# Six additions of weights in DRAM at other places, and a later split of one stage's mixed tiles

### What is the reference?

```python
# attention: queries attend to keys of the same cluster
q_assign = argmax(einsum('bhsd,hcd->bhsc', q_n, c_n)); k_assign = ...   # B, H, S, D = 2, 8, 768, 64; 16 clusters
scores = where(q_assign == k_assign, scale * q @ k.T, -1e9)
x = softmax(scores) @ v                    # reshaped to 1536 tokens x 512
# first block of layers: d_model 512, d_ff 1024
x = ((x @ w1) * (x @ w2) @ w3) @ w_out
# second: d_model 512, d_ff 2048
h = x @ w_in
g = h * clip(h + 3, 0, 6) / 6
out = g @ w_out                            # everything float32
```

### Which lines change?

Before, the first half's sums take four, two and two additions of 512 KB, and the second half's the same; after, each half takes one of 2 MB and two of 1 MB, six in all. For h = 0 they stand in the first wide stage's step 6 and in the first down product's steps 7 and 13 (before: down steps 6, 8, 10, 12 and the second wide stage's steps 1 and 3); for h = 1 in the second down product's steps 7 and 13 and in the third wide stage's step 2 (before: second wide stage's steps 4 to 7, second down product's steps 3 and 9). The copies are 32 of 256 KB, three per block in the first wide stage and two per block in the second; the copy of `wq[0]` (k = 4) is gone, and the third and fourth wide stages load that quarter from `wq`, with a DMA of its own. ScalarE and VectorE split the mixed x tiles of the fourth wide stage behind the next step's `relu` and `hardswish` of the third wide stage, where they stood at the end of the step.

```diff
-SMALL_COPIES = [(k, 0, 2 * part, 2) for k in (0, 1, 2, 4) for part in range(4)][:14]
-LARGE_COPIES = [(4, 0, 4, 4), (3, 0, 0, 4), (3, 0, 4, 4)] + [(k, 1, 4 * part, 4) for k in range(4) for part in range(2)]
-COPIES, ADDS = (16 * 17, 16 * 8), (16 * 4, 16 * 2, 16 * 2)
+COPY_PIECES = [[(k, h, 2 * part) for k in range(4) for part in range(4)] for h in range(2)]
...
@@ load_next (SyncE)
+                        if kind == "wide" and half:
+                            sp.dma_start(into[:, 0, :], w_sum[3, 0, of % STEPS]).then_inc(s_stage[1][n % 2], 16)
+                            sp.dma_start(into[:, 1, :], wq[0, 0, of % STEPS]).then_inc(s_stage[1][n % 2], 16)
+                            continue
                         if kind == "wide":
-                            source = w_sum[3:5, 0, of % STEPS] if half else wq[2:4, 0, of % STEPS]
+                            source = wq[2:4, 0, of % STEPS]
...
+            def copy_pieces(h, first, last):
+                for k, _, f in COPY_PIECES[h][first:last]:
+                    sp.dma_start(w_sum[k, h, f:f + 2], wq[(1, 2, 2, 3)[k], h, f:f + 2]).then_inc(s_copied[h], 16)
...
                 f = n - (WIDE_FIRST[0] + 2)
-                if f < STEPS - 1:
-                    copy_piece(*SMALL_COPIES[2 * f])
-                    copy_piece(*SMALL_COPIES[2 * f + 1])
-                if n == WIDE_FIRST[1] + 1:
-                    for i, piece in enumerate(LARGE_COPIES):
-                        sp.wait_ge(s_down, i + 1)
-                        copy_piece(*piece)
+                if f < 6:
+                    copy_pieces(0, 3 * f, 3 * f + 3)
+                f = n - (WIDE_FIRST[1] + 2)
+                if 0 <= f < STEPS:
+                    copy_pieces(1, 2 * f, 2 * f + 2)
...
@@ GpSimd
+            def add_sums(h, k):
+                if k:
+                    pool.wait_ge(s_added[h], 16 * k)
+                else:
+                    pool.wait_ge(s_copied[h], 16 * len(COPY_PIECES[h]))
+                into, source = ((slice(0, 2), wq[0:2, h]), (2, w_sum[0, h]), (3, w_sum[2, h]))[k]
+                nc.gpsimd.dma_start(w_sum[into, h], source, accum_op=ALU.add, max_dma_last_dim=8192).then_inc(s_added[h], 16)
...
-                    if q == 1 and f == 1:
-                        add_second(0)
-                    if q == 1 and f == 3:
-                        add_third(0)
-                    if q == 1 and f >= 4:
-                        add_first(1, f - 4)
+                    if q == 0 and f == STEPS - 2:
+                        add_sums(0, 0)
+                    if q == 2 and f == 2:
+                        add_sums(1, 2)
...
-                    if q == 0 and i in (6, 8, 10, 12):
-                        add_first(0, i // 2 - 3)
-                    if q == 1 and i == 3:
-                        add_second(1)
-                    if q == 1 and i == 9:
-                        add_third(1)
+                    if i in (7, 13):
+                        add_sums(q, i // 13 + 1 - q)
...
@@ ScalarE (VectorE the same with mix_low)
+                    if q == 2 and f:
+                        mix_high(3, "wide", f - 1)
...
-                    if q < 3:
+                    if q < 2:
                         mix_high(q + 1, "wide", f)
...
                 if q == 2:
+                    mix_high(3, "wide", STEPS - 1)
```

More of the change, by code:

```diff
@@ L366, in program @@
         kept = nc.dram_tensor("kept", (2, 3, P, 2 * QUAD), F32, kind="Internal").ap()
-        w_sum = nc.dram_tensor("w_sum", (5, 2, STEPS, P, QUAD), F32, kind="Internal").ap()
+        w_sum = nc.dram_tensor("w_sum", (4, 2, STEPS, P, QUAD), F32, kind="Internal").ap()
         recip_rows = nc.dram_tensor("recip_rows", (2, 2 * HALF), F32, kind="Internal").ap()
@@ L406, in program @@
         s_copied, s_sum_in = [sem(f"w_sum_copied{h}") for h in range(2)], [sem(f"sum_in{i}_in") for i in range(2)]
-        s_added = [[sem(f"w_sum_added{h}{k}") for k in range(3)] for h in range(2)]
+        s_added = [sem(f"w_sum_added{h}") for h in range(2)]
         s_gsum, s_take, s_take_act, s_merge = [sem(f"gated_sums_ready{f}") for f in range(STEPS)], sem("out_parts_by_dve"), sem("out_parts_by_act"), sem("out_parts_merged")
@@ L456, in sums_ready, with stage_loads @@
             return 2 * g + 2 if g < LATE else LATE + g + 1
-        def stage_loads(n):
-            return 16 * (GATE0 // SETS + (n - GATE0) // 2 + 1)
+        def stage_loads(n, half):
+            twice = [k for k in (*range(WIDE_FIRST[2], WIDE_FIRST[2] + STEPS), *range(WIDE_FIRST[3], WIDE_FIRST[3] + STEPS))
+                     if half and k <= n and k % 2 == n % 2]
+            return 16 * (GATE0 // SETS + (n - GATE0) // 2 + 1 + len(twice))
         def wait_block_free(eng, n, half):
@@ L515, in load_next @@
                                  w_sum[0:3, 0, of % STEPS].rearrange("k p c -> p k c")).then_inc(s_sum_in[of % 2], 16)
-            def copy_piece(k, h, first, tiles):
-                at = slice(first, first + tiles)
-                sp.dma_start(w_sum[k, h, at], wq[(1, 2, 2, 3, 0)[k], h, at]).then_inc(s_copied[h], 16)
+            def copy_pieces(h, first, last):
+                for k, _, f in COPY_PIECES[h][first:last]:
+                    sp.dma_start(w_sum[k, h, f:f + 2], wq[(1, 2, 2, 3)[k], h, f:f + 2]).then_inc(s_copied[h], 16)
             def load_wo(*tiles):
@@ L618, in _ @@
                 if n == WIDE_FIRST[2]:
-                    for k in range(3):
-                        sp.wait_ge(s_added[0][k], ADDS[k])
+                    sp.wait_ge(s_added[0], 48)
                 if n == OUT_FIRST[0]:
-                    for k in range(3):
-                        sp.wait_ge(s_added[1][k], ADDS[k])
+                    sp.wait_ge(s_added[1], 48)
                 if n == OUT_FIRST[1] + 3:
@@ L736, in weight_sums @@
                 raw = stage[n % 2]
-                pool.wait_ge(s_stage[0][n % 2], stage_loads(n))
-                pool.wait_ge(s_stage[1][n % 2], stage_loads(n))
+                pool.wait_ge(s_stage[0][n % 2], stage_loads(n, 0))
+                pool.wait_ge(s_stage[1][n % 2], stage_loads(n, 1))
                 if g == 0:
@@ L1051, in block_high_next @@
                 cols = A22 if half and WIDE_FIRST[0] <= n < WIDE_FIRST[2] else halves[half]
-                act.wait_ge(s_stage[half][n % 2], stage_loads(n))
+                act.wait_ge(s_stage[half][n % 2], stage_loads(n, half))
                 nc.scalar.copy(b_hi[n % 2][:, cols], stage[n % 2][:, cols]).then_inc(s_hi[half], 1)
@@ L1587, in _ @@
                         hardswish(g - 1, 21)
+                    if q == 2 and f:
+                        mix_low(3, "wide", f - 1)
                     if wide and q < 2:
@@ L1616, in _ @@
                 if q == 2:
+                    mix_low(3, "wide", STEPS - 1)
                     for i in range(OUT_EARLY):
```

### What did one profiled run look like?

How to read it: one execution, slowest core, us unless ns; L and a number is a source line. 1 busy time by engine, 2 the same in 40 slices (tenths; PEclk the granted TensorE clock), 3 DMA queues, 4 the chain that set the end, 5 groups by cost and what they waited for, 6 DMA issues and landing times.

```text
span 734.3 us, 12636 instructions
## 1 busy us (share of the span) xinstructions
PE 705.7 (96%) x4451; PEld 625.0 (85%) x4451; DVE 543.8 (74%) x774; ACT 405.6 (55%) x786; POOL 395.0 (54%) x411
## 2 busy tenths in 40 slices
PE   8999999999999999999898999599999999999998
PEld 6787667767767768999897989599999999999998
DVE  6238878878778885778875995957899478876684
ACT  6226656556566674454353443356676488775541
POOL 5953634534443657997858984826674246542000
PEclk9999999999999999999899999999999999999999
DMA  8637747746655304443666544616643569999413
GB/s 294 182 105 210 174 105 172 165 117 157 157 142 123 91 17 140 158 144 116 187 161 141 119 85 117 148 44 171 165 116 92 175 179 223 184 244 229 141 29 129
DMA packets 68813, 107.37 MB, mean 146 GB/s; under 512 B 15360, under 2 KB 47616, under 8 KB 67328
## 3 DMA queue, kind: packets, MB, share of 16 engines
q1 hardware_dynamic: 51072, 80.80, 38.5%
q0 software_dynamic: 9472, 21.00, 15.6%
q10 hardware_dynamic: 8208, 4.77, 2.3%
HBM read 68.71 MB, written 22.59 MB: 124 GB/s over the span
## 4 chain that ended last, share of the span: by engine, by line
PE 58%; POOL 11%; DVE 10%; issue 8%; DMA 8%; ACT 3%; SPq 1%; ACTq 0%; POOLq 0%; DVEq 0%
PE ps L1663 10%; PE ps L1665 10%; PE ps L1664 10%; PE ps L1789 8%; PE ps L1775 8%; PE ps L1763 5%; PE ps L1765 4%; DMA w_sum<-in_wq 3%; DMA sum_in<-w_sum 3%; POOL b_lo L731 2%; DVE pair L1521 2%; POOL mix L778 2%; DVE g_lo L1527 2%; DVE part L1502 2%; POOL f_lo L809 1%
## 5 line engine op out<-in xcount | busy, mean ns | idle before, releaser
L731 POOL TENSOR_TENSOR b_lo<-stage,b_hi 128x512 fp32r<-128x512 f32 x66 | 88.3, 1338 | 81.3 <-ACT b_hi L1053 81.3
L1381 DVE TENSOR_REDUCE neg_max<-ps 128x1 f32<-128x768 f32 x96 | 91.2, 951 | 23.2 <-PE ps L1765 23.0
L958 ACT ACTIVATE probs<-ps,neg_max 128x768 f32<-128x768 f32 x96 | 86.7, 903 | 31.8 <-DVE neg_max L1381 31.1
L1663 PE MATMUL ps<-b_hi,o_hi 128*128 128x256 f32 x336 | 95.3, 284 | 0.9 <-DVE o_lo L1539 0.9
L1665 PE MATMUL ps<-b_hi,o_lo 128*128 128x256 f32 x336 | 95.0, 283 | 0.0
L1664 PE MATMUL ps<-b_lo,o_hi 128*128 128x256 f32 x336 | 95.0, 283 | 0.0
L1775 PEld LDWEIGHTS ps<-ident,probs 128*128 128x128 f32 x576 | 65.2, 140 | 17.7 <-issue 8.3
L1775 PE MATMUL ps<-ident,probs 128*128 128x128 f32 x576 | 78.1, 276 | 0.0
L1452 DVE COPY probs_t<-ps 128x512 f32<-128x512 f32 x96 | 64.0, 682 | 16.7 <-PE ps L1775 16.3
L1502 DVE TENSOR_TENSOR part<-part,ps 128x384 f32<-128x384 f32 x96 | 52.3, 547 | 27.5 <-PE ps L1665 18.7
L1539 DVE TENSOR_TENSOR o_lo<-pair,o_hi 128x768 fp32r<-128x768 f32 x56 | 55.2, 996 | 21.8 <-ACT o_hi L1177 21.7
(11 more groups left out here) (142 smaller groups left out, 1968.4 us busy)
## 6 DMA issues: line engine op xcount, KB each, us to landing
qk_ops<-qk_split SPq DMA_DIRECT2D x32, 384.0 KB, 5.7
pair<-pair POOLq DMA_DIRECT2D x32, 384.0 KB, 6.4
stage<-in_w SPq DMA_DIRECT2D x46, 256.0 KB, 3.8
stage<-w_sum SPq DMA_DIRECT2D x32, 256.0 KB, 2.8
stage<-in_wq SPq DMA_DIRECT2D x28, 256.0 KB, 3.3
qk_raw<-in_qk SPq DMA_DIRECT2D x16, 384.0 KB, 4.8
qk_ops<-qk_split SPq DMA_DIRECT2D x32, 192.0 KB, 5.1
sum_in<-w_sum SPq DMA_DIRECT2D x16, 384.0 KB, 3.7
```

Source lines behind the costliest of these rows:

```text
L731: nc.gpsimd.tensor_tensor(b_lo[n % 2][:, cols], stage[n % 2][:, cols], b_hi[n % 2][:, cols].bitcast(F32), ALU.subtract).then_inc(s_lo[half ...
L958: nc.scalar.activation(probs[g % PROBS][:].rearrange("p (a b) -> p a b", a=2), scores[g % 2], ACT.Exp, bias=neg_max[:, g:g + 1], scale=1.0 ...
L1381: nc.vector.tensor_reduce(neg_max[:, g:g + 1], scores[g % 2], AX.XY, ALU.max, negate=True).then_inc(s_max, 1)
L1663: nc.tensor.matmul(psum, w_hi, m_hi, start=start, stop=False, skip_group_check=read_between)
```

### How fast was the old version?

| | us |
|---|---|
| median of 3 runs | 737.1 (736.05 to 739.43) |
| profiled execution, its own time | 736.22 |
| its span | 734.3 |
| PE busy | 705.7 (96%) |
| DVE (VectorE) busy | 543.8 (74%) |
| ACT (ScalarE) busy | 405.6 (55%) |
| POOL (GpSimd) busy | 395.0 (54%) |

### What happened to the run time?

The edit cost 13.8% of the run time.

The changed kernel takes 840.26 us (median; 839.97 to 840.59), the kernel before beside it 738.26 us: a ratio of 1.138 (95% interval 1.133 to 1.143), 102 us slower. It lies far above the forecast range.

The account below looks back on a forecast made before the run. TensorE, 96% busy, was taken to bound the span. Removing waits and lowered clock in 380:420 (5.7 us) and 460:480 (8.9 us), less 5.5 us put back for VectorE, gave 9.1 us less: 728 us, range 720 to 740.

Parts of the forecast that it names:

- the price of the 2 MB addition: End of first wide stage and second down product: 2 MB additions stretch VectorE longer than 512 KB ones; 5.5 us put back.
- the sum: Whole kernel: 5.7 us gained in 380:420 plus 8.9 us in 460:480, less 5.5 us put back, 9.1 us less.
- the waits for additions and loads: TensorE's idle time and lowered clock, 5.7 us in 380:420 and 8.9 us in 460:480, laid mostly to the additions.
- these additions landed late (25.5 us): One 512 KB addition takes 25.5 us to land beside the large copies, and GpSimd waits for it at 393.7 us.
- strongest way to the other side: Two 2 MB additions hold VectorE 20 us each; GpSimd waits in the down product: about 743 us; chance of slower 0.18.
- VectorE's stretch: Right after GpSimd issues two additions, a VectorE instruction of normally 0.55 us takes 10.7 us, costing TensorE 4.2 us.
- emptying the down products and the loads' neighbourhood: No large copies in down products, no additions beside loads before second wide stage's end; part of 5.7 and 8.9 us gains.
- the later split of the mixed tiles: Mixed tiles split half a step later, where VectorE and ScalarE have slack (TensorE idle 1.6 us in 500:540); counted as nothing.

### Why was the prediction wrong?

The forecast was 728 us (720 to 740), 9 us faster; the kernel takes 840.3 us, 102 us slower. The main cause is one instruction: the first addition of each half, 2 MB with a slowest dimension of size 2, is moved by 2 of the core's 16 DMA engines (12.6% of 16 busy while it runs) and lands after 82.9 and 84.7 us. GpSimd's program waits for it in the down product, for 53.4 and 76.1 us, and with GpSimd stand `f_lo` and `b_lo`, for which TensorE idles 51.2 and 65.1 us. With nothing changed but the order of that addition's dimensions, 128 rows in front, it lands after 14 us and the kernel takes 724.4 us.

The step of the forecast that failed is the price of the 2 MB addition: the sum put back 5.5 us for its effect on VectorE and nothing for its time to land. The waits for that landing cost TensorE 116.3 us.

- **That the waits for additions and loads cost the kernel before some 15 us.** Right in size. With the additions of the kernel before written by rows, at their old places, it takes 722.1 us, 1.9% less than the 735.8 us beside it, and GpSimd's 10.8 us of waits for them are gone.
- **That these additions landed late (25.5 us) because large copies ran beside them.** Wrong, and it hid the rest. With copies and loads left in place and only the dimensions reordered, nothing that touches `w_sum` takes over 10.7 us to land. They were late because each 512 KB ran on two engines. The profile before had the sign: the last of each four additions with two matrices in front landed after 25.5 and 24.8 us, those of one contiguous block of the same 512 KB after at most 8.9; and the one of 24.8 us was issued at 437.2 us, 71 us after the last copy.
- **That 2 MB in one instruction costs what it stretches VectorE, 5.5 us in all.** This is the step that failed: the price was looked for on the wrong engine. Four additions of 512 KB issued together keep eight engines busy; merged into one they use two, and the landing goes from about 25 to 84 us. I took no time to land for the merged addition at all. Merging the four in the kernel before, all else untouched, gave 828.1 us. The "strongest way to the other side" had GpSimd wait for the 2 MB, but by a growing VectorE stretch and with 743 us, about 6 us of a loss of 102.
- **That VectorE's stretch might grow with the bytes.** It did not: right behind the 2 MB additions the longest VectorE operation took 2.9 and 5.9 us in the changed kernel and 8.5 and 4.3 in the kernel before with its four merged, beside the 512 KB ones before up to 10.7 us. The 5.5 us themselves were not too small: TensorE's waits for VectorE's `g_lo` are 2.5 us in the changed kernel and 5.3 with 128 rows.
- **That emptying the down products and the loads' neighbourhood gains.** Small once the additions have their engines: 719.3 us (six runs, 717.9 to 720.3) with the new places and the split at its old place, 722.1 us (six runs beside them, 720.4 to 725.0) with the old places. That is 2.7 us, which no run divides between the places, the number of additions and the copies. What I had put down to the places was nearly all to be had from the order of dimensions.
- **That the later split of the mixed tiles counts nothing.** Wrong: alone it makes the kernel before 0.75% slower (interval 0.41 to 1.10%), and putting it back takes the changed kernel from 840.3 to 834.7 us and the one with 128 rows from 724.4 to 719.3. I took TensorE's small idle time there as a sign that nothing could be lost; it says only what is left to gain.

With 128 rows in front the changed kernel is 9.1 us faster than the kernel before beside it (724.4 against 733.5), exactly the 9.1 us of the sum. That is luck: the later split took some 5 us that the sum did not count, and most of the waits that it took away go with the order of the dimensions and not with the places.

What stays open: why single VectorE operations right behind GpSimd's DMA issues take 2 to 11 us instead of 0.55, and why, with the later split, other operations of its chain took longer too (no run here varied either).

### What carries over to other kernels?

Before DMAs are merged, look at the size of the slowest dimension of both sides: with 2 in front each DMA here ran on two engines, and four such additions landed their 2 MB in 26.9 us where the one that holds them all took 84.7. Reordering the dimensions so that a multiple of 16 stands in front (32 and 128 were run) moves the same bytes in the same pieces, and made both kernels faster, 840.3 to 724.4 us and 735.8 to 722.1 us. A DMA share in the windows that stays at 0.13 (2 of 16), 0.25 or 0.5 while everything waits is the sign; and a landing is to be compared with that of another DMA of the same bytes before a neighbour is blamed for it.

### What did the runs show of the hardware?

- Additions from DRAM to DRAM moved 12.1 to 13.0 GB/s for each DMA engine that they kept busy: 2 MB in 84 us on two engines, in 14 us on 12.3 on average. Instructions with 2 in front, issued one behind the other, took different pairs of engines (4.1 engines busy with two of them, 8.2 with four). The Trainium skill, "DMA: Bandwidth & Descriptors", section "Why a DMA increments its semaphore by 16 and not by 1", has a cursor that hands DMAs from GpSimd on fewer than 16 engines the next ones in turn; the two counts agree.
- A 2 MB addition occupies GpSimd for 1.9 to 2.1 us with 2 in front and 1.2 to 1.4 us with 128 in front, so what it costs GpSimd to issue says nothing of its landing.
